# Softplus of a three-stage kernel: 1 + e moved to ScalarE, rounding rest in one VectorE step

### Which function is being tuned?

```python
# attention: q, k, v are (8, 8, 576, 64); chunks of 64 keys
scores = scale * np.matmul(q_c, k_c.transpose(0, 1, 2, 4, 3))
attn = np.exp(scores - np.max(scores, axis=-1, keepdims=True))
attn = attn / (np.sum(attn, axis=-1, keepdims=True) + 1e-09)
x = np.matmul(attn, v_c)                      # -> 4608 tokens x 512
# first layer: w_in 512 x 2048, w_out 2048 x 512
h = x @ w_in
g = np.maximum(h, 0.0) + np.log1p(np.exp(-np.abs(h)))
x = g @ w_out
# second layer: w1, w2, w3 512 x 768, w_out 768 x 512
h = np.maximum(np.maximum(x @ w1, x @ w2), x @ w3)
out = h @ w_out
```

### What does the change do?

Before, after e = exp(-|h|), ScalarE takes log(e + 1) in one step, and VectorE takes four steps: r = (e + 1) - 1; log - r; + e; + max(h, 0). After it, ScalarE first writes the rounded s = 1 + e to gsum, then log(s) in a second step. VectorE takes three steps: x = (s - 1) - e, written over e, beside the logarithm; log - x; + max(h, 0). With the low part of g, VectorE has four steps a block in place of five, and ScalarE five in place of four. ScalarE now writes gsum, so it waits until the low part of g of block f-2 has been read from it.

```diff
@@ scalar, tile
                     act.wait_ge(expo_done, n + 1)
-                    nc.scalar.activation(logs[:], expo[:, f % 2], ACT.Ln, bias=1.0)\
-                        .then_inc(logs_done, 1)
+                    if not first or f >= 2:
+                        act.wait_ge(g_split, n - 1)
+                    nc.scalar.activation(gsum[:, f % 2], expo[:, f % 2], ACT.Identity, bias=1.0)\
+                        .then_inc(plus_one, 1)
+                    act.wait_ge(plus_one, n + 1)
+                    nc.scalar.activation(logs[:], gsum[:, f % 2], ACT.Ln).then_inc(logs_done, 1)
@@ vector, tile
-                    dve.wait_ge(expo_done, n + 1)
-                    nc.vector.tensor_scalar(gsum[:, b], expo[:, b], 1.0, 1.0, ALU.add, ALU.subtract)\
-                        .then_inc(rounded, 1)
-                    dve.wait_ge(rounded, n + 1)
+                    dve.wait_ge(plus_one, n + 1)
+                    nc.vector.scalar_tensor_tensor(out=expo[:, b], in0=gsum[:, b], scalar=1.0,
+                                                   in1=expo[:, b], op0=ALU.subtract,
+                                                   op1=ALU.subtract).then_inc(excess_done, 1)
+                    dve.wait_ge(excess_done, n + 1)
                     dve.wait_ge(logs_done, n + 1)
-                    nc.vector.tensor_tensor(gsum[:, b], logs[:], gsum[:, b], ALU.subtract)\
+                    nc.vector.tensor_tensor(gsum[:, b], logs[:], expo[:, b], ALU.subtract)\
                         .then_inc(rest_done, 1)
                     dve.wait_ge(rest_done, n + 1)
-                    nc.vector.tensor_tensor(gsum[:, b], gsum[:, b], expo[:, b], ALU.add)\
-                        .then_inc(log1p_done, 1)
-                    dve.wait_ge(log1p_done, n + 1)
                     nc.vector.scalar_tensor_tensor(out=gsum[:, b], in0=h_ps[b], scalar=0.0,
                                                    in1=gsum[:, b], op0=ALU.max, op1=ALU.add)\
                         .then_inc(g_done, 1)
```

More of the change, by code:

```diff
@@ L144, in build @@
         logs_done = sem("logs_done")
-        rounded = sem("rounded")
+        plus_one = sem("plus_one")
+        excess_done = sem("excess_done")
         rest_done = sem("rest_done")
-        log1p_done = sem("log1p_done")
         g_done = sem("g_done")
```

### Where does the old version spend its time?

How to read it: one execution, slowest core, us unless ns; L and a number is a source line. 1 busy time by engine, 2 the same in 40 slices (tenths; PEclk the granted TensorE clock), 3 DMA queues, 4 the chain that set the end, 5 groups by cost and what they waited for, 6 DMA issues and landing times.

```text
span 1498.1 us, 21379 instructions
## 1 busy us (share of the span) xinstructions
PE 1456.9 (97%) x8368; PEld 1176.9 (79%) x8368; DVE 873.4 (58%) x1442; ACT 520.6 (35%) x893; POOL 125.5 (8%) x118
## 2 busy tenths in 40 slices
PE   5899999999999999999999999999999999999999
PEld 4677887878878788787788778888888888888887
DVE  6888888888888888888887872121212122122211
ACT  3344445454454444445444341211112121211211
POOL 6641000000000000000001930000000000000000
PEclk9999999999999999999999999999999999999999
DMA  7331102012020111201101310101010110101000
GB/s 232 86 106 36 64 22 71 23 42 69 23 71 21 43 52 41 71 22 43 50 8 57 105 35 29 51 6 56 0 56 14 42 41 15 56 0 56 14 14 28
DMA packets 38078, 70.14 MB, mean 47 GB/s; under 512 B 4224, under 2 KB 4224, under 8 KB 38016
## 3 DMA queue, kind: packets, MB, share of 16 engines
q1 hardware_dynamic: 38016, 69.22, 14.4%
HBM read 51.38 MB, written 17.83 MB: 46 GB/s over the span
## 4 chain that ended last, share of the span: by engine, by line
PE 86%; DVE 9%; ACT 3%; issue 1%; DMA 1%; DVEq 0%; SPq 0%; ACTq 0%
PE pair L329 28%; PE pair L330 28%; PE pair L331 28%; DVE gsum L716 2%; DVE gsum L713 2%; PE pair L371 1%; DVE gsum L719 1%; PE pair L343 1%; DVE gsum L709 1%; DVE probs_t L664 1%; ACT g_hi L507 1%; ACT expo L529 1%; ACT expo L527 1%; DVE row_sum L641 1%; DMA k_sb<-k_dram 1%
## 5 line engine op out<-in xcount | busy, mean ns | idle before, releaser
L329 PE MATMUL pair<-x_hi,win_hi 128*128 128x512 f32 x1152 | 457.4, 397 | 21.2 <-DVE gsum L719 11.7
L330 PE MATMUL pair<-x_hi,win_lo 128*128 128x512 f32 x1152 | 452.1, 392 | 0.0
L331 PE MATMUL pair<-x_lo,win_hi 128*128 128x512 f32 x1152 | 451.2, 392 | 0.0
L329 PEld LDWEIGHTS pair<-x_hi,win_hi 128*128 128x128 f32 x1152 | 217.8, 189 | 76.7 <-DVE gsum L719 16.3
L331 PEld LDWEIGHTS pair<-x_lo,win_hi 128*128 128x128 f32 x1152 | 217.8, 189 | 47.0
L330 PEld LDWEIGHTS pair<-x_hi,win_lo 128*128 128x128 f32 x1152 | 217.9, 189 | 44.9
L329 PE MATMUL pair<-g_hi,wout_hi 128*128 128x512 f32 x576 | 227.3, 395 | 2.2 <-DVE g_lo L676 2.2
L507 ACT CAST g_hi<-gsum 128x512 fp32r<-128x512 f32 x144 | 89.3, 620 | 401.1 <-DVE gsum L719 379.4
L331 PE MATMUL pair<-g_lo,wout_hi 128*128 128x512 f32 x576 | 227.1, 394 | 0.0
L330 PE MATMUL pair<-g_hi,wout_lo 128*128 128x512 f32 x576 | 227.0, 394 | 0.0
L765 DVE TENSOR_TENSOR branch_max<-pair,first_branch 128x512 f32<-128x512 f32 x54 | 37.4, 692 | 298.3 <-PE pair L331 280.5
(11 more groups left out here) (73 smaller groups left out, 1342.6 us busy)
## 6 DMA issues: line engine op xcount, KB each, us to landing
q_sb<-q_dram SPq DMA_DIRECT2D x36, 256.0 KB, 3.3
k_sb<-k_dram SPq DMA_DIRECT2D x36, 256.0 KB, 3.8
v_sb<-v_dram SPq DMA_DIRECT2D x36, 256.0 KB, 2.9
out_dram<-stage SPq DMA_DIRECT2D x36, 256.0 KB, 2.0
y_scratch<-stage SPq DMA_DIRECT2D x32, 256.0 KB, 2.1
y_raw<-y_scratch SPq DMA_DIRECT2D x32, 256.0 KB, 3.3
raw<-w_out_dram SPq DMA_DIRECT2D x22, 256.0 KB, 2.9
raw<-w_max_dram SPq DMA_DIRECT2D x18, 256.0 KB, 2.6
```

The source lines that it names most:

```text
L329: pe.matmul(ps, w_hi, x_hi_, start=start, stop=False)
L330: pe.matmul(ps, w_lo, x_hi_, start=False, stop=False)
L331: return pe.matmul(ps, w_hi, x_lo_, start=False, stop=stop)
```

### How long did it take before?

| what | value |
|---|---|
| measured time, median of 3 runs | 1499.1 us (1496.71 to 1499.33) |
| profiled execution, its own time | 1499.88 us |
| span of the profile | 1498.1 us |
| TensorE (PE) busy | 1456.9 us, 97% |
| VectorE (DVE) busy | 873.4 us, 58% |
| ScalarE (ACT) busy | 520.6 us, 35% |
| GpSimd (POOL) busy | 125.5 us, 8% |
| first layer ends at about | 899 us |
| L709 on DVE, rounded (e + 1) - 1, median of one | 427 ns |
| L713, L716 and L719 on DVE, median of one | 693, 692 and 691 ns |
| L529 exp and L532 log on ACT, one at 230 and 231 us | 0.63 and 0.64 us |

### What happened to the run time?

Faster: a run takes 0.78% less time than it did.

The kernel after takes 1486.0 us (median of 5 runs, 1483.39 to 1487.34) against 1496.71 us for the kernel before, run beside it (5 runs, 1495.03 to 1499.33): a ratio of 0.9922, 95% interval 0.9905 to 0.9939. It is faster, by 10.7 us (by the interval, 9.1 to 14.2 us), three times the 3.5 us that were forecast and outside the range. The two profiled executions lie 13.9 us apart (spans 1498.1 and 1484.2 us); the profiled execution before took 1499.88 us, above the median, so the parts read from the profiles sum to more than the medians show.

The account below looks back on a forecast made before the run. The prediction took TensorE to bound both layers. It counted 3 us from the first tile and 0.5 us from scattered later waits, 3.5 us of 1499.1, and forecast 1495.5 us, range 1491.5 to 1499.2.

Parts of the forecast that it names:

- the first tile, put at 3 us: First tile: VectorE's shorter steps beside GpSimd's weight splitting were to save 3 us, most of the 3.5 us forecast.
- the last tile, put at nothing: Last tile: no term of its own; outside the first tile only 0.5 us was counted, from scattered later waits.
- VectorE sets the pace in the first tile, beside GpSimd: First tile: VectorE's steps stretch beside GpSimd's weight splitting, 4.84 us in a row in block 1, so the gain lies there.
- about 1 us less a block: First tile: three steps of 2.7 to 3.9 us replace 4.84 us, in four or five blocks up to 70 us.
- the waits of 11.7 us for the last softplus step and 9.4 us for x_lo: Whole span: TensorE's waits for these steps, claimed as the most that the change can touch.
- At the tile boundaries the path stays as long: Tile boundaries: ScalarE sets the pace, and the waits of 1.1 us a boundary stay, give or take 0.1 us each.
- ScalarE has the room for it: Each block: ScalarE gets about 0.63 us more work and was claimed to have room for it.
- the feared slowdown to 1502 us: Where ScalarE leads: its longer chain delays g, boundary waits grow 0.3 us each; slower by over 0.2% had chance 0.06.

### Why was the prediction wrong?

The prediction had the right direction and the right place to begin with, and missed the size: 3.5 us forecast, 10.7 us measured. Two terms of its sum failed: the first tile, put at 3 us, gave 8.8 us, and the last tile, put at nothing, gave 4.8 us (each by a run with the new form in that tile alone).

The main cause of the gain is that the change takes stretched VectorE steps off the path in the two tiles in which GpSimd splits weights. VectorE steps that read SBUF with both operands, and the one-operand step (e + 1) - 1, become longer beside GpSimd's instructions: in the last tile, from 820 to 860 us, they averaged 1220, 1375 and 889 ns, and 693, 692 and 427 ns once GpSimd's weight splitting had been moved out of that tile. That move alone shortened the tile from 91.6 to 87.4 us with the old softplus; the change shortened it to 87.8. Letting the two two-operand steps read PSUM, with five steps as before, gave 10.3 us, and leaving out the one-operand step gave 11.7 us, each as much as the whole change (10.7 us). One stretched step fewer, or the same steps unstretched, is enough: beyond that TensorE sets the pace again (after the change it was busy 99.8 of the 100 us from 790 to 890).

The Trainium skill, SBUF — State Buffer, "Who interferes with whom", says that VectorE and GpSimd share one pair of SBUF ports as an exclusive lock, and that VectorE contends when both inputs are in SBUF and GpSimd reads SBUF, or when it runs in a two-port mode. The traces agree in this: steps with an operand in PSUM stayed at 686 to 694 ns beside GpSimd, and a VectorE step with two operands in SBUF that began at 835.28 us, while GpSimd ran, took 1.68 us and ended 0.55 us after that GpSimd instruction.

Point by point:

- **"VectorE sets the pace in the first tile, beside GpSimd"**: right, and the mechanism behind most of the gain. With the new form in the first tile alone the kernel took 1490.04 us against 1498.87.
- **Its size: about 1 us less a block, four or five such blocks up to 70 us, counted as 3 us**: the term that failed most. The first tile gave 9.2 us in the profiles and 8.8 us by the run of that tile alone. Its own figures did not add up: four or five blocks at 1 us are 4 to 5 us, and its three steps of 2.7 to 3.9 us against 4.84 leave 0.9 to 2.1 us a block, of which it took the low end. And the blocks did not end at 70 us: GpSimd was busy 12.35 of the 15 us from 80 to 95, a row that stood in the table before, and 8.96 of those from 110 to 125. The waits went on too: TensorE stood 2.5 us up to 96.06 us before.
- **The last tile** was missing from the sum: the prediction named the first tile as the place of the gain and had TensorE busy 98.9% of the time everywhere else. That figure holds from 150 to 350 us; from 790 to 900 us it was 107.23 of 110 us, or 97.5%. The last tile holds no attention of a next tile, but the second layer's weights are split there: GpSimd was busy 55.6 us between 790 and 900 us. The blocks' last softplus steps came 6.1 us apart on average before (six intervals from 824.67 to 861.50 us) and 5.5 us apart after (six from 823.57 to 856.74 us), where TensorE needs 5.54 us a block. The new form in that tile alone gave 4.8 us.
- **That the waits of 11.7 us for the last softplus step and 9.4 us for x_lo are the most that the change can touch**: the gain stayed below their sum of 21.1 us, but more than half of it came from elsewhere. These waits fell by 6.4 of the 13.9 us, those for g_lo by 2.0 us, and TensorE's busy time itself fell by 4.6 us (1456.9 to 1452.3). A part of that is the clock: behind the 2.5 us wait that ended at 96.06 us the stretch from 93 to 100 us had a granted clock of 0.76, partly at the lower of the two levels (1.2 GHz, the full one being 2.4), and TensorE worked 4.48 of 7 us. After the change the same stretch had 1.00 and 7.00 us.
- **"At the tile boundaries the path stays as long"**: right. The six steady waits went from 1.12 to 1.05 us each. 0.63 us more ahead of the logarithm and 0.69 us less behind it cancel.
- **"ScalarE has the room for it"**: wrong as a reason, and no row was given for it. One more ScalarE step ahead of the logarithm, with VectorE left as it was, cost 64 us (1562.37 against 1498.16). The softplus of a block is a ring through ScalarE and VectorE, since ScalarE rounds g of one block before it takes |h| of the next: 4.72 us a turn before (last softplus steps at 74.17 and 78.89 us, GpSimd mostly idle), 4.67 us after (68.52 and 73.19 us), 5.47 us with the extra step (259.14 and 264.61 us), and TensorE needs 5.54 us a block without the attention that comes on top. The change was safe because it put a step into the ring and took one of about the same length out, as the two turns of 4.72 and 4.67 us show, and the feared slowdown to 1502 us did not come.

One part stays open. Before VectorE's first softplus step the kernels run the same instructions, and yet it began at 35.09 us before and 34.07 us after; in the other traces it began between 32.88 and 35.32 us. A step ahead of it, which scales the attention's rows with both operands in SBUF, took from 0.69 to 1.63 us, and in both kernels it ended about 0.55 us after an instruction of GpSimd. So about 1 us of the 9.2 may be chance, which is also the side on which the profiles' 13.9 us exceed the 10.7 us of the medians. The other 8.2 us lie behind that step.

### What carries over to other kernels?

Before a VectorE step is priced, look at what GpSimd does beside it and where the step's operands lie: compare minimum and maximum of each step, and take the busy windows of GpSimd over the whole span, not only at the start. An operand that is in PSUM anyway can be worth as much as a step removed. The room of an engine is the slack of the ring that it stands in, not its idle share, and a single turn of the ring is not enough to judge it: here 4.7 us stood against 5.54, and 0.63 us more still cost 64 us, since the blocks with attention use up the slack of the others.

### What did the runs show of the hardware beyond that?

The step with the shortest median, 427 ns with one operand in SBUF, is stretched like the others, up to 1478 ns, while transposes and reductions of the attention beside GpSimd kept their length (0.43 to 0.44 and 0.67 to 0.69 us). The delay goes both ways. GpSimd's busy time for the same weight splitting was 125.5 us before and 126.3 after the change, but 116.7 us with the two VectorE steps on PSUM and 115.4 us with the last tile's splitting moved out of that tile. The change itself did not spare GpSimd anything.

One more step of 0.63 us on ScalarE cost 64.2/144 = 0.45 us a block in all, though the ring with it (5.47 us) still fits into TensorE's 5.54 us. The blocks with attention are why it doesn't fit in the long run. In a steady tile the last softplus steps came 4.8, 5.4, 6.7 and 5.9 us apart before, 22.8 us for four blocks (158.96 to 181.75 us), and 5.5, 6.0, 6.7 and 5.9 us apart with the extra step, 24.0 us (157.62 to 181.66 us). The two long blocks kept their length, and the two in which the softplus used to catch up no longer could. Of the 61.7 us between the two spans, 34 us are idle time of TensorE, and 27.7 us are a rise of its busy time (1456.9 to 1484.6 us), with the granted clock at 0.97 to 0.98 from 150 to 800 us in place of 1.00. Why each of the six boundary waits grew by 2.8 us, and not by 0.63, was not followed up.
